# Retention blocks reordered, the gate product taken from fp16 halves, and one weight conversion moved into the routing

## What was changed

Before each block, TensorE now makes the scores of the block ahead, and VectorE masks them into one of two buffers. The blocks are written out without loops. The outputs have one bank instead of two. TensorE turns the fp16 high and low halves of a block, two blocks late, instead of its fp32 form; ScalarE instead of VectorE copies them out of the banks. The gate product is three fp16 products of halves, with the gate's weights scaled and split once at the start, and its result is scaled back in one more VectorE operation. The last two k-v products and state masks are gone. Of expert 1's weights, two high pieces are converted in the retention; the other two, and all four low pieces, in the routing; GpSimd's subtraction of piece 2 stands between its routing work and the first gather, that of piece 3 ahead of gather 6. Expert 2's weights are loaded after the first tile's first product instead of in the retention. ScalarE's conversions are made in halves of 1024 columns. In the retention ScalarE's piece for block T comes after the high half of T-1 and the copies of T-2. The zeroing of the output tail waits for the end of the retention.

```diff
@@ -290,6 +295,7 @@
...
             sp.wait_ge(zero_ready, 1)
+            sp.wait_ge(y_done, NT)
             sp.dma_start(od[LEAST * P:, :].rearrange("(t p) n -> p t n", p=P),
@@ -401,13 +407,17 @@
...
+                for n in range(0, WC, WC // 2):
+                    last = nc.scalar.activation(whi[:, at + n:at + n + WC // 2], raw[:, j, n:n + WC // 2], ACT.Copy)
+                last.then_inc(hi_done, 1)
...
+                for n in range(0, WC, WC // 2):
+                    last = nc.scalar.activation(wlo[:, at + n:at + n + WC // 2], raw[:, j, n:n + WC // 2], ACT.Copy, scale=LO)
+                last.then_inc(w_ready, 1)
...
+            def scale_x(T):
+                j = T % 4
+                act.wait_ge(rescale_done, T + 1)
+                if T >= 4:
+                    act.wait_ge(xs_stored[j], T // 4 * 16)
+                nc.scalar.activation(xs_hi[:, j, :], x_sb[T % 2], ACT.Copy, scale=rescale[:, T:T + 1]).then_inc(xs_done[j], 1)
+            def copy_xT(T, n):
+                act.wait_ge(xT_done[n], T + 1)
+                if T >= 1:
+                    act.wait_ge(gate_done, T)
+                nc.scalar.activation(xT[n], xTbank[n], ACT.Copy).then_inc(xT_copied[n], 1)
+            for T in range(NT + 1):
+                if T >= 1:
+                    scale_x(T - 1)
+                if T >= 2:
+                    copy_xT(T - 2, 0)
+                    copy_xT(T - 2, 1)
+                    store_x(T - 2, (T - 2) % 4)
+                e, j = T // 4, T % 4
+                if e == 0:
+                    hi(0, 0, j)
+                elif e == 1:
+                    lo(0, 0, j)
+                elif e == 2:
+                    reload(0, j)
+                    if j >= 2:
+                        hi(1, 1, j - 2)
+            copy_xT(NT - 1, 0)
+            copy_xT(NT - 1, 1)
             store_x(NT - 1, 3)
...
+            gz = logits[:, :, E:2 * E]
             s0 = small[:, 0, :].rearrange("p (t s) -> p t s", s=E)
...
+            act.wait_ge(logits_done, 1)
             nc.scalar.activation(s0, gz, ACT.Abs).then_inc(abs_done, 1)
...
             nc.scalar.activation(small[:, 2, :], small[:, 1, :], ACT.Ln, bias=1.0).then_inc(soft_done, 1)
+            hi(1, 1, 2)
+            hi(1, 1, 3)
+            for j in range(2):
+                lo(1, 1, j)
             act.wait_ge(margin_done, 1)
...
+            for j in range(2, 4):
+                lo(1, 1, j)
             act.wait_ge(tables_ready, 1)
+            act.wait_ge(h_done, 1)
+            for j in range(4):
+                reload(1, j)
@@ -600,13 +624,15 @@
...
+            decay_v(0)
+            decay_v(1)
+            for T in range(NT):
+                if T + 2 < NT:
+                    decay_v(T + 2)
+                if T >= 3 and T < 7:
+                    reduce_raw(0, 0, T - 3)
+            reduce_raw(1, 1, 0)
+            reduce_raw(1, 1, 1)
@@ -616,6 +642,7 @@
...
                                         ).then_inc(tokens_placed, 1)
+            reduce_raw(1, 1, 2)
             pool.wait_ge(tail_zeroed, 16)
@@ -631,6 +658,8 @@
...
             for t in range(SLOTS + 2):
+                if t == 6:
+                    reduce_raw(1, 1, 3)
                 if t in (20, 22, 24, 26):
@@ -716,56 +744,72 @@
...
+            def mask_scores(T):
...
+                if T >= 2:
+                    dve.wait_ge(y_done, T - 1)
+                V.tensor_tensor(probs[T % 2], scores, c("causal").unsqueeze(1).to_broadcast([P, H, P]), ALU.mult
                                 ).then_inc(probs_done, 1)
...
+            def decay_y(T):
                 dve.wait_ge(y_done, T + 1)
...
+                g = c("ydecay")[:, T // B * H:(T // B + 1) * H]
+                V.tensor_tensor(x_sb[T % 2].rearrange("p (h d) -> p h d", h=H), ybank.rearrange("p (h d) -> p h d", h=H),
                                 g.unsqueeze(2).to_broadcast([P, H, D]), ALU.mult).then_inc(x_done, 1)
+            def range_x(T):
+                dve.wait_ge(x_done, T + 1)
+                am0 = hun[:, T:T + 1]
+                own(V.tensor_reduce(am0, x_sb[T % 2], AX, ALU.max, apply_absolute_value=True))
+                power_of_two(am0, unscale[:, T:T + 1], rescale[:, T:T + 1]).then_inc(rescale_done, 1)
+            def mask_state(T):
+                b = T % B
                 dve.wait_ge(kv_done, T + 1)
...
+                                c("block").unsqueeze(1).to_broadcast([P, HP, P]), ALU.mult).then_inc(state_ready[b], 1)
+            def low_of_x(T):
+                j = T % 4
+                dve.wait_ge(xs_done[j], T // 4 + 1)
+                V.scalar_tensor_tensor(xs_lo[:, j, :], x_sb[T % 2], rescale[:, T:T + 1], xs_hi[:, j, :],
+                                       ALU.mult, ALU.subtract).then_inc(xs_low, 1)
+            mask_scores(0)
+            dve.wait_ge(gate_loaded, 16)
+            wg = wg_sb.rearrange("p k s -> p (k s)")
+            wtop, wun, wsc = wgs[:, 0:1], wgs[:, 1:2], wgs[:, 2:3]
+            own(V.tensor_reduce(wtop, wg, AX, ALU.max, apply_absolute_value=True))
+            V.tensor_scalar(wspread, c("ident"), 0.0, wtop, ALU.mult, ALU.add).then_inc(wg_range, 1)
+            def split_gate():
+                dve.wait_ge(wg_spread, 1)
+                own(V.tensor_reduce(wtop, bank[:, 6, 0:P], AX, ALU.max))
+                own(power_of_two(wtop, wun, wsc))
+                hi, lo = wg16[:, :, 0:2 * E], wg16[:, :, 2 * E:4 * E]
+                own(V.tensor_scalar(hi, wg_sb[:, :, :], wsc, None, ALU.mult))
+                V.scalar_tensor_tensor(lo, wg_sb[:, :, :], wsc, hi, ALU.mult, ALU.subtract).then_inc(wg_ready, 1)
+            for T in range(NT + 1):
+                if T == 2:
+                    split_gate()
+                if T > 0:
+                    decay_y(T - 1)
+                if T + 1 < NT:
+                    mask_scores(T + 1)
+                if T > 0:
+                    range_x(T - 1)
+                if 0 < T <= NT - B:
+                    mask_state(T - 1)
+                if T > 0:
+                    low_of_x(T - 1)
@@ -777,7 +821,12 @@
...
+            uw = small[:, 10, 0:NT]
+            own(V.tensor_scalar(uw, unscale[:, :], wun, None, ALU.mult))
+            dve.wait_ge(gate_done, NT)
+            gl = gbank.rearrange("p (t s) -> p t s", s=2 * E)
+            V.tensor_tensor(logits, gl, uw.unsqueeze(2).to_broadcast([P, NT, 2 * E]), ALU.mult).then_inc(logits_done, 1)
+            gv = logits
             rev = c("rev").unsqueeze(1).to_broadcast([P, NT, E])
@@ -1010,92 +1059,112 @@
...
+            def scores_of(T):
+                j = T % 4
+                pe.wait_ge(qk_loaded[j], T // 4 * 16 + 16)
+                if T >= 1:
+                    pe.wait_ge(probs_done, T)
                 for hp in range(HP):
...
+                        last = M(scores[:, h2 * HP + hp, :], qkv_sb[rows_of, j, DM:2 * DM][:, cols],
+                                 qkv_sb[rows_of, j, 0:DM][:, cols], start=True, stop=True)
                 last.then_inc(scores_done, 1)
...
+            def transpose_x(T, n):
+                j = T % 4
+                if n == 0:
+                    pe.wait_ge(xs_done[j], T // 4 + 1)
+                else:
+                    pe.wait_ge(xs_low, T + 1)
+                if T >= 1:
+                    pe.wait_ge(xT_copied[n], T)
+                part = (xs_hi, xs_lo)[n]
+                for k in range(KD):
+                    last = nc.tensor.transpose(xTbank[n][:, k * P:(k + 1) * P], part[:, j, k * P:(k + 1) * P], c16[:, 3 * P:4 * P])
+                last.then_inc(xT_done[n], 1)
+            def gate(T):
+                for n, part in ((0, 0), (0, 1), (1, 0)):
+                    pe.wait_ge(xT_copied[n], T + 1)
+                    for k in range(KD):
+                        last = M(gbank[:, T * 2 * E:(T + 1) * 2 * E], xT[n][:, k * P:(k + 1) * P],
+                                 wg16[:, k, part * 2 * E:(part + 1) * 2 * E],
+                                 start=(k == 0 and n == part == 0), stop=(k == KD - 1 and n == 1))
+                last.then_inc(gate_done, 1)
+            def products_kv(T):
+                j = T % 4
                 pe.wait_ge(v_decayed, T + 1)
+                pe.wait_ge(state_ready[T % B], T // B + 1)
                 for hp in range(HP):
...
+                    last = M(kvbank[T % B][:, cols], qkv_sb[:, j, 2 * DM:3 * DM][:, cols], qkv_sb[:, j, 3 * DM:4 * DM][:, cols],
+                             start=False, stop=False, skip_group_check=True)
                 last.then_inc(kv_done, 1)
...
+            def outputs_of(T):
+                j = T % 4
                 pe.wait_ge(probs_done, T + 1)
...
+                pe.wait_ge(v_decayed, T + 1)
+                pe.wait_ge(state_ready[T % B], T // B + 1)
+                if T >= 1:
+                    pe.wait_ge(x_done, T)
                 for hp in range(HP):
...
+                    M(ybank[:, cols], qkv_sb[:, j, 0:DM][:, cols], state[:, T % B, cols], start=True, stop=False)
                     for h2 in range(2):
```

(97 more changed lines are left out.)

108 lines of the change are left out of this document (8 added, 100 removed).

## The program it belongs to

```python
B, H, S, D = 2, 8, 768, 64                       # retention
for t in range(S):
    state = gamma * state + einsum('bhd,bhe->bhde', k[:, :, t], v[:, :, t])
    y[:, :, t] = einsum('bhd,bhde->bhe', q[:, :, t], state) / sqrt(D)
x = y as 1536 tokens x 512
noisy = x @ w_gate + log1p(exp(x @ w_noise)) * noise       # 8 experts, the top two of each token
out = sum over the two experts: weight * relu(x @ w1[e]) @ w2[e]   # 512 -> 1024 -> 512
h = out @ w_in                                    # 512 -> 1024, then SoLU and a layer norm
return ln(h * softmax(h)) * g_ln @ w_out
```

## Baseline

| what | value |
|---|---|
| median of 3 runs | 590.89 us (581.02 to 595.86) |
| profiled execution: its time, its span | 577.74 us, 575.7 us |
| mean granted TensorE clock | 0.973 |
| busy in 10 to 90 us (PE, DVE, ACT, POOL) | 73.5, 56.7, 35.6, 50.6 us |
| granted clock in 90 to 105 us | 0.57 |
| DVE per block: mask scores (L737), low half (L722) | 1.21 us, 1.01 us |
| DVE per block: decay of y (L745), mask state (L750), range (L757) | 0.69, 0.68, 0.68 us |
| DVE per block: three small operations (L715 to L717) | 0.15 to 0.16 us each |
| ACT: high half of a block (L439), conversion of one weight piece (L404, L410) | 0.72 us, 1.9 us |
| first expert product of the first tile (L1109) | starts at 120.04 us |

### Profiler output for the unedited kernel

One profiled execution on the slowest core, in us unless ns is written; L12 is line 12 of the kernel. 1 busy time (PEld: TensorE's weight loads), 2 busy tenths in 40 slices (PEclk: granted clock), 3 DMA queues, 4 the chain that ended last, 5 costly groups with the idle time before them and its releaser, 6 DMA issues.

```text
span 575.7 us, 9923 instructions
## 1 busy us (share of the span) xinstructions
PE 527.6 (92%) x2778; PEld 274.6 (48%) x2779; DVE 354.3 (62%) x741; ACT 232.3 (40%) x218; POOL 268.1 (47%) x243
## 2 busy tenths in 40 slices
PE   7989894788998899999999999989988779999997
PEld 5888883344443344444444444434433334444443
DVE  3777775824665456556565555645556858788760
ACT  0335652000353162433423513542702656576663
POOL 2396760465785573534525515552714434352121
PEclk9999996699999999999999999999998889999999
DMA  8988985099899897795695796694564875856343
GB/s 314 369 315 302 344 312 184 18 224 233 209 293 293 159 296 182 188 297 125 194 264 128 226 230 132 209 225 95 117 158 128 124 133 134 177 128 153 84 103 79
DMA packets 150119, 113.34 MB, mean 197 GB/s; under 512 B 130960, under 2 KB 131088, under 8 KB 145488
## 3 DMA queue, kind: packets, MB, share of 16 engines
q1 hardware_dynamic: 138048, 56.86, 44.4%
q10 hardware_dynamic: 7488, 41.25, 20.1%
q0 software_dynamic: 4560, 14.95, 9.4%
HBM read 65.83 MB, written 15.47 MB: 141 GB/s over the span
## 4 chain that ended last, share of the span: by engine, by line
PE 58%; DMA 18%; DVE 11%; issue 6%; SPq 2%; POOL 2%; ACT 2%; DVEq 0%; ACTq 0%; POOLq 0%
PE bank L1109 27%; PE bank L1117 25%; DMA work<-work 10%; PE bank L1073 2%; PE bank L1070 2%; DVE work L737 2%; DMA raw<-raw 2%; DVE work L890 2%; DMA rows<-qkv 2%; SPq L314 1%; DVE bank L884 1%; DMA raw<-weights 1%; DVE hun L757 1%; POOL work L616 1%; POOL rows L657 1%
## 5 line engine op out<-in xcount | busy, mean ns | idle before, releaser
L599 POOL TENSOR_TENSOR raw<-raw,whi 128x512 f32<-128x512 f32 x144 | 165.9, 1187 | 136.7 <-ACT whi L404 128.4
L1117 PE MATMUL bank<-whi,work 128*128 (+1 forms) x640 | 151.1, 379 | 10.5 <-DMA work<-work 9.3
L404 ACT ACTIVATE whi<-raw 128x2048 f16<-128x2048 f32 x36 | 68.0, 1907 | 151.5 <-PE bank L1109 98.1
L1117 PEld LDWEIGHTS bank<-whi,work 128*128 128x128 f16 x640 | 62.0, 98 | 88.6 <-issue 9.9
L1109 PE MATMUL bank<-whi,work 128*128 x448 | 101.3, 379 | 3.0 <-DMA work<-rows 2.0
L410 ACT ACTIVATE wlo<-raw 128x2048 f16<-128x2048 f32 x36 | 68.5, 1903 | 58.0 <-POOL raw L599 57.8
L1117 PE MATMUL bank<-wlo,work 128*128 (+1 forms) x320 | 75.6, 379 | 0.0
L872 DVE TENSOR_SCALAR work<-work 128x512 f16<-128x512 f16 (+1 forms) x57 | 35.5, 622 | 63.8 <-DMA work<-work 57.8
L1109 PEld LDWEIGHTS bank<-whi,work 128*128 128x128 f16 x448 | 43.8, 98 | 56.6 <-issue 6.3
L672 POOL TENSOR_TENSOR raw<-work,raw 128x512 f16<-128x512 f32 x24 | 28.9, 1225 | 74.5 <-ACT raw L542 74.5
L884 DVE TENSOR_SCALAR_CACHE_REDUCE bank<-bank 128x1024 f32<-128x1024 f32 x28 | 34.5, 1231 | 44.3 <-PE bank L1109 44.3
(11 more groups left out here) (132 smaller groups left out, 560.6 us busy)
## 6 DMA issues: line engine op xcount, KB each, us to landing
raw<-weights ACTq DMA_DIRECT2D x36, 1024.0 KB, 5.7
rows<-qkv SPq DMA_DIRECT2D x24, 512.0 KB, 7.5
expert_out<-work SPq DMA_DIRECT2D x27, 256.0 KB, 2.3
x_by_tile<-work ACTq DMA_DIRECT2D x12, 256.0 KB, 5.5
out<-work SPq DMA_DIRECT2D x12, 256.0 KB, 2.0
expert_out<-rows SPq DMA_DIRECT2D x1, 1792.0 KB, 15.9
work<-work SPq DMA_TRANSPOSE x56, 3.3
rows<-x_by_tile,slot_tok POOLq DMA_INDIRECT x33, 4.9
```

Source lines behind the costliest of these rows:

```text
L404: nc.scalar.activation(whi[:, at:at + WC], raw[:, j, :], ACT.Copy).then_inc(hi_done, 1)
L599: last = nc.gpsimd.tensor_tensor(part, part, whi[:, at + n:at + n + 512], ALU.subtract)
L1117: last = M(into, part[:, k, :], w[:, bass.ds(at + (WHALF + k * DM), DM)], start=start and k == 0, stop=stop and k == KF - 1)
```

## Expected

Retention was taken as bound by a ring of waits at 6.4 us per block, TensorE alone at 6.0. Terms 2 + 2.5 + 1 less about 3 us (chance of 6.0 us blocks) gave some 2.5 us later: 593 us, range 581 to 603.

## Timing with the edit

The edit cost 5.0% of the run time.

| what | before | after |
|---|---|---|
| median of 4 runs | 586.13 us (581.02 to 595.86) | 608.04 us (603.97 to 611.72) |
| ratio, 95% interval | | 1.0504 (1.0437 to 1.0571) |
| span of the profiled execution | 575.7 us | 609.7 us |
| mean granted TensorE clock | 0.973 | 0.927 |
| outputs of block 11 start | 85.73 us | 82.80 us |

Some executions fall into a slower state with a lower granted clock, and the ratios here compare only executions outside it, which is why 1.0504 is more than the quotient of the two medians. The profiled executions lie at the two ends (611.72 us is the slowest of the four after, 577.74 us is faster than all four before), so their spans differ by more than the medians do.

What follows compares the result with a forecast made beforehand.

Steps and rivals of the forecast that it cites:

- loading expert 2 amid the first gathers may cost another microsecond: At the first gathers before the first tile: loading expert 2's weights there may add about 1 us.
- The rival: First tiles: expert 2's load slows turning transfers, 4 us on each of three tiles, 605 us; slower by over 2%: 0.13.
- ScalarE's first weight piece: Retention start: it waits for data until 23.51 us ahead of the first high half, holding VectorE; block 2's outputs at 29.3 us.
- a ring of waits: Retention, per block: mask, range, ScalarE's high half and copies, gate, next scores; 6.1 us by durations, 6.4 us with hand-overs.
- the 6.0 us put on TensorE alone: Retention, per block: TensorE alone could do a block in about 6.0 us, against 6.87 us before.
- the twelve gate products: Retention, per block: the fp32 gate product of 1.02 us becomes twelve short fp16 ones, estimated at 0.7 us.
- Block 11's outputs: Late retention: they start near 86.9 us, nine blocks after block 2's, against 85.7 us in the kernel before.
- the routing began: After the retention: the routing was forecast to start about 2 us later than before.
- The ring's weak link: Retention: ScalarE's high half and two copies stand behind the range, the gate product behind the copies; no separate copy time given.
- The subtraction before the first gather: After the routing: GpSimd's subtraction, about 4.6 us, fills an idle 2.10 us and moves the first tile by some 2.5 us.
- Up to the first tile: Retention through routing to the first tile: routing about 2 us later, then some 2.5 us for GpSimd's subtraction.

## Review

### Why the prediction was wrong

The prediction was 593 us with a range of 581 to 603 us and 0.78 for no change beyond 2%; the kernel took 608.04 us, 1.0504 times the kernel before (1.0437 to 1.0571). It started from a median of 590.89 us before the change and added some 2.5 us; the four runs beside the result had a median of 586.13 us.

**The main cause.** The change loads expert 2's weights (four loads of 1 MB) right after the first tile's first product instead of in the retention. The DMA turn (transposing transfer) of that tile's hidden rows, on which its second product waits, then lands 31.55 us after its issue instead of 4.49 us, and TensorE idles 27.93 us. With most of the bytes of these four loads left out (16 of 2048 columns kept) and all else as changed, the turn landed in 4.46 us, the idle time was 1.07 us, and the ratio fell from 1.0504 to 1.0105 (0.9871 to 1.0338), an interval that contains 1. With the loads moved late in the kernel before and nothing else changed, the ratio was 1.026 (1.0167 to 1.0354), with a gap of 20.03 us.

**The step that failed: "loading expert 2 amid the first gathers may cost another microsecond".** The prediction gives no working for this microsecond. What the runs showed in its place is 26.5 us more of idle time (27.93 against 1.46 us) ahead of one product. A turn does not get through by its small share of the bytes: while the loads were under way, 85 packets of turns passed with 85 packets of weights in 4 us, and those were 0.02 and 0.61 MB. With the loads moved late in the kernel before, the count was 150 to 149 and 158 to 159 in two stretches of 4 us. From this I conclude that a turn of many small packets waits for about one large packet per packet of its own. The Trainium skill, "DMA: Bandwidth & Descriptors", section "Queues, rings and completion order", says that each DMA engine goes round its queues by whole packets. The trace agrees with it in these stretches, if the profile's packets are the ones meant: 85 to 85, and 590 to 593 where the weight loads were cut into rows of 2 KB; in others more turn packets passed than weight packets (497 to 115 from 144 to 148 us of the changed kernel). The count doesn't explain the whole landing: from 152 to 156 us only 14 weight packets passed, and the turns still moved slowly (234 packets). With the loads cut into rows of 2 KB the first half of the turn landed sooner and the idle time fell to 15.82 us, but the second half landed late, the first tile's second product ended where it did before (170.59 against 170.81 us), and the ratio was 1.0563 (1.0403 to 1.0723). And with the four loads issued one at a time, each behind another product, two of them were enough for a landing of 26.36 us. How long a starved turn takes in all is therefore not settled by the packet count alone, and stays open.

**The rival was named and priced too low.** The strongest way to be slower was said to be just this load, at 4 us on each of three tiles and 605 us in all. The mechanism held, and the 605 us came near the 608.04 us measured, but the size per turn did not: 27 us on one turn instead of 4 us on each of three. It fell on one tile, because TensorE's queue has nothing else ahead of the first tile's second product once the second tile's first product is done. The prediction gave all slower outcomes together a chance of 0.13.

**The rest of the change adds to it.** In the changed kernel the second product of the first tile starts 12.54 us later than with the late loads alone. Of that, 2.20 us lie in the start of the first tile and 2.45 us in its first product, for which the granted clock from 121 to 129 us was 0.68: the products that keep TensorE busy end at 115.40 us, and it then idles 5.69 us, where before it idled 1.96 us. The other 7.9 us match the longer landing, 31.55 against 23.65 us. With GpSimd's subtraction of the last piece moved from among the gathers to ahead of them the landing was 24.30 us instead of 31.55, but the first tile started 5.45 us later, and the ratio stayed at 1.0484 (1.0295 to 1.0673).

**The retention: start right, period mis-sized.** The prediction said that ScalarE's first weight piece, which waits for its data, holds VectorE and so block 2 back. ScalarE waits for it until 23.04 us, and block 2's outputs start at 29.49 us, where 29.3 was forecast. That the number fits so well is in part luck, as the reason given is only part of the wait: the last 2.2 us of TensorE's idle 5.21 us are VectorE's split of the gate's weights (26.36 to 28.60 us), which the prediction doesn't name. It also leaves out the granted clock, 0.50 from 29 to 40 us after TensorE's idle 5.21 us, which made block 2 take 10.3 us. The prediction had a ring of waits set the period at 6.4 us per block, through VectorE's range, ScalarE's copies, the gate and the next scores. It didn't: in the steady part a block took 5.59 us with TensorE not waiting, below even the 6.0 us put on TensorE alone. Of these 0.41 us, 0.25 us are the twelve gate products, which took 0.45 us instead of the estimated 0.7. Block 11's outputs start at 82.80 us; 86.9 was forecast and 85.73 is the time before. So the routing began 2.55 us earlier instead of 2 us later. The ring's weak link, ScalarE's copies, did show: TensorE waited 2.62 us for one behind block 11 in the changed kernel. With expert 1's conversions and expert 2's loads put back into the retention it waited 7.9 us in all for them, block 11's outputs started at 89.19 us and the first tile at 124.07 us.

**The subtraction before the first gather: right.** The prediction has GpSimd's subtraction, put where GpSimd idled before the first gather, delay the first tile by 2.5 us. The slot numbers are made 1.88 us earlier than before (108.40 against 110.28 us), the first gather comes 0.78 us later (113.10 against 112.32 us): 2.66 us lost between the two.

**In sum.** Up to the first tile, forecast near 4.5 us late, the kernel was 1.05 us late. The term that decided, the late loads of expert 2, was put at 1 us. In the profiles the stretch between the first tile's two products grew by 28.9 us: 26.5 us of idle time and 2.45 us in the first product at the lower clock. Most of the idle time is the loads' (it was 1.07 us with most of their bytes left out), but how much of the 27 us of landing is packets of weights ahead of the turn's, and how much the slow stretch behind them, stays open.

### What to carry to other kernels

Before a load is moved "to where there is time", ask which small latency-bound transfers it will run beside, and count packets too, not only bytes. Here four megabytes of bulk loads held a turn on the critical path up by 19 to 27 us, and where one megabyte stood just ahead of it, it took 6 to 9 us longer. A stretch in which an engine has only one thing to wait for (the first tile, before the pipeline is full) was a bad place for it here. Spacing the loads out or cutting their packets did not bring the time back here; taking their bytes out of the stretch did.

### What the runs showed of the hardware that was not expected

- Turns and weight loads passed packet for packet in several stretches of 4 us: 85 and 85, with turn packets of some 0.25 KB (0.15 MB by 590) against 7.2 KB, and 590 and 593 with weight packets of 1.8 KB. In other stretches more turn packets passed, as 497 to 115. Gathers are caught too: after 132.67 us the next was issued only at 149.29 us, with 15.68 us of waiting for rows to land.
- Turns that are starved stayed slow when most of the loads had passed. From 152 to 156 us of the changed kernel the DMA view has

```profile
q1 hardware_dynamic: 234, 0.06, 135.9%
q0 software_dynamic: 11, 0.04, 8.6%
q10 hardware_dynamic: 14, 0.09, 5.4%
```

  that is, 234 turn packets whose times fill more than the 16 engines' whole 4 us, where before the change 1,778 passed between 132 and 136 us at 65.0%. No run here shows what they wait for. With most of the late loads' bytes left out, the profiled execution had such a stretch too, later: a single 1 MB load took 24.3 us to land, the turns beside it 25.7 and 26.6 us, and TensorE idled 14.07 us.
- The kernel with the same four loads issued one by one behind products was slower than with them issued at once: 619.03 us at the least against 603.97. Two of them alone, 7 us apart, already held the turn for 26.36 us.
